# A gated recurrence in chunks: state steps fused per head, phase rounding moved to ScalarE, near scores in 32-wide tiles

### What is the reference?

```python
B, H, S, D = 4, 8, 768, 48
mag = np.sqrt(a_re * a_re + a_im * a_im)
scale = np.minimum(mag, 0.999) / (mag + 1e-06)
a_re_n, a_im_n = (a_re * scale, a_im * scale)
for t in range(S):
    ar, ai = (a_re_n[:, :, t, :, None], a_im_n[:, :, t, :, None])
    new_re = ar * S_re - ai * S_im
    new_im = ar * S_im + ai * S_re
    kv = np.einsum('bhd,bhe->bhde', k[:, :, t], v[:, :, t])
    S_re, S_im = (new_re + kv, new_im)
    y[:, :, t] = np.einsum('bhd,bhde->bhe', q[:, :, t], S_re)
x = y.transpose(0, 2, 1, 3).reshape(B * S, H * D)
x = moe(x)            # 8 experts, capacity routing, two matmuls with relu
out = (x @ w_a * (x @ w_b)) @ w_out
```

### What was edited?

Three things in the chunk loop. Each step of the state becomes one operation per head (the state times a per-partition decay, plus the new part in PSUM), 16 small ones per chunk in place of four large ones, with the factor of the second step made in a small operation of its own. The rounding of the phase goes from VectorE to ScalarE (an addition of the rounding constant), and VectorE keeps one operation, with the sign of the phase turned over. The near product of a head is made in four tiles of 32 by 32 in place of two of 64 by 64. Ahead of the loop TensorE runs 44 small products, which move the place of its loop in the program.

```diff
+LINE_FILL = 44
...
-        step(pool, nc.gpsimd.memset(last_row[:], 1.0))
+        step(pool, nc.gpsimd.memset(last_row[:], -1.0))
...
+            def whole_turns(m, i):
+                act.wait_ge(s["summed"], after("summed", m, i + 1))
+                nc.scalar.activation(turns[:], ps_e1[:, 0:HD], ACT.Identity, bias=to_whole[:, 0:1]
+                                     ).then_inc(s["turns_made"], 1)
...
-                nc.scalar.activation(cos_sin[:, :, 1, :], phase[:], ACT.Sin, scale=TWO_PI)
+                nc.scalar.activation(cos_sin[:, :, 1, :], phase[:], ACT.Sin, scale=-TWO_PI)
...
-                if mid:
-                    copy_turned(mid[0], 1)
+                copy_turned(mid[0], 1)
+                if u is not None:
+                    whole_turns(m2, u)
...
-                    for j in range(0, P, C):
-                        ts = slice(j, j + C)
-                        mm = nc.tensor.matmul(ps_s[ts, h * C:h * C + C], kd[:, h, ts], qd[:, h, ts],
+                    for j in range(0, P, TILE):
+                        ts = slice(j, j + TILE)
+                        at = h * C + j % C
+                        mm = nc.tensor.matmul(ps_s[ts, at:at + TILE], kd[:, h, ts], qd[:, h, ts],
                                               start=True, stop=True, tile_position=(0, j))
...
+            def fill_lines(products):
+                for _ in range(products):
+                    nc.tensor.matmul(ps_u[0:W0, 0, 0:W0], tri_half[:, 0:W0], tri_half[:, 0:W0], start=True, stop=True)
...
                 sum_spans(0, 0, 1)
+                fill_lines(LINE_FILL)
                 keep_running(FIRST_RUN)
...
             def first_step(g, u):
-                nc.vector.tensor_tensor(decayed[:], state[:, u, 0, :, :], tot(u, 0), ALU.mult
-                                        ).then_inc(s["decayed"], 1)
-                dve.wait_ge(s["decayed"], after("decayed", g, 1))
+                go = going_on[:, g:g + 1] if isinstance(g, int) else going_on[:, bass.ds(g, 1)]
+                nc.vector.tensor_scalar(kept[:], span_dec[:, u, :, TOT_AT + 1], go, None, ALU.mult
+                                        ).then_inc(s["kept_made"], 1)
                 dve.wait_ge(s["added"], after("added", g))
-                nc.vector.tensor_tensor(in_banks(state[:, u, 1, :, :]), in_banks(decayed[:]), new(0), ALU.add
-                                        ).then_inc(s["stepped"], 1)
+                for h in range(H):
+                    ins = nc.vector.scalar_tensor_tensor(state[:, u, 1, h, :], state[:, u, 0, h, :],
+                                                         span_dec[:, u, h, TOT_AT:TOT_AT + 1], new(h, 0),
+                                                         ALU.mult, ALU.add)
+                ins.then_inc(s["stepped"], 1)
...
             def second_step(g, u):
-                go = going_on[:, g:g + 1] if isinstance(g, int) else going_on[:, bass.ds(g, 1)]
                 dve.wait_ge(s["stepped"], after("stepped", g, 1))
-                nc.vector.scalar_tensor_tensor(decayed[:], state[:, u, 1, :, :], go, tot(u, 1), ALU.mult, ALU.mult
-                                               ).then_inc(s["decayed"], 1)
-                dve.wait_ge(s["decayed"], after("decayed", g, 2))
+                dve.wait_ge(s["kept_made"], after("kept_made", g))
                 dve.wait_ge(s["y_summed"], after("y_summed", g, 1, back=1))
-                nc.vector.tensor_tensor(in_banks(state[:, 1 - u, 0, :, :]), in_banks(decayed[:]), new(1), ALU.add
-                                        ).then_inc(s["stepped"], 1)
+                for h in range(H):
+                    ins = nc.vector.scalar_tensor_tensor(state[:, 1 - u, 0, h, :], state[:, u, 1, h, :],
+                                                         kept[:, h:h + 1], new(h, 1), ALU.mult, ALU.add)
+                ins.then_inc(s["stepped"], 1)
...
-            def reduce_phase(m, i, bank=ps_e1):
+            def reduce_phase(m, i):
...
-                dve.wait_ge(s["summed"], after("summed", m, i + 1))
-                nc.vector.tensor_scalar(turns[:], bank[:, 0:HD], ROUND, ROUND, ALU.add, ALU.subtract
-                                        ).then_inc(s["turns_made"], 1)
                 dve.wait_ge(s["turns_made"], after("turns_made", m, i + 1))
                 dve.wait_ge(s["sines_made"], after("sines_made", m, 1, back=1))
-                nc.vector.tensor_tensor(phase[:, i, :], bank[:, 0:HD], turns[:], ALU.subtract
-                                        ).then_inc(s["reduced"], 1)
+                nc.vector.scalar_tensor_tensor(phase[:, i, :], turns[:], ROUND, ps_e1[:, 0:HD], ALU.subtract, ALU.subtract
+                                               ).then_inc(s["reduced"], 1)
```

More of the change, by code:

```diff
@@ L24 @@
 NJ = P // C
+TILE = 32
 W0 = 8
@@ L205, in attention @@
     eps = sb("eps", [P, 1])
+    to_whole = sb("to_whole", [P, 16])
     going_on = sb("going_on", [DK, G])
@@ L281, in other_constants @@
     def other_constants(pool):
+        step(pool, nc.gpsimd.memset(to_whole[:], ROUND))
         step(pool, nc.gpsimd.memset(going_on[:], 1.0))
@@ L323, in attention @@
         state = sbi("state", [DK, 2, NJ, H, D])
-        decayed = sbi("decayed", [DK, H, D])
+        kept = sbi("kept", [DK, 2 * H])[:, 0:H]
         ysb = sbi("ysb", [P, 2, HD])
@@ L340, in attention @@
                "qk_decayed": 2, "rotated": 2, "kxt_made": 2,
-               "q_scaled": 2, "scaled8": 2, "scaled16": 2, "scaled32": 2, "masked": 1, "decayed": 2, "stepped": 2}
+               "q_scaled": 2, "scaled8": 2, "scaled16": 2, "scaled32": 2, "masked": 1, "kept_made": 1, "stepped": 2}
         per.update({"squared": 1, "re_abs": 1, "im_squared": 1, "mag_squared": 1, "logged": 1, "mag_made": 1, "mag_logged": 1,
@@ L695, in half_sines @@
                 nc.scalar.activation(cos_sin[:, i, 0, :], phase[:, i, :], ACT.Abs).then_inc(first_abs, 1)
-                nc.scalar.activation(cos_sin[:, i, 1, :], phase[:, i, :], ACT.Sin, scale=TWO_PI)
+                nc.scalar.activation(cos_sin[:, i, 1, :], phase[:, i, :], ACT.Sin, scale=-TWO_PI)
                 act.wait_ge(first_abs, i + 1)
@@ L780, in start @@
                 sines(1)
+                act.wait_ge(const_made, 3)
             def body(late, mid, pre, prep):
@@ L1124, in vector_part @@
         def vector_part(dve):
-            credit(dve, "q_scaled", "scaled8", "scaled16", "scaled32", "masked", "decayed", "stepped",
+            credit(dve, "q_scaled", "scaled8", "scaled16", "scaled32", "masked", "kept_made", "stepped",
                    "mag_squared", "den_made", "newton", "den_inverted", "twice_made", "log_made", "left_made",
@@ L1163, in scale @@
                                             ).then_inc(s[f"scaled{w}"], 1)
-            tot = lambda u, j: span_dec[:, u, :, TOT_AT + j:TOT_AT + j + 1].broadcast_to([DK, H, D])
-            in_banks = lambda x: x.rearrange("p (n h) d -> p n h d", n=2)
-            new = lambda j: ps_u[0:DK, :, 0:HH * NJ * D].rearrange("p n (h j d) -> p n h j d", j=NJ, d=D)[:, :, :, j, :]
+            new = lambda h, j: ps_u[0:DK, h // HH, (h % HH * NJ + j) * D:(h % HH * NJ + j + 1) * D]
             def first_step(g, u):
-                nc.vector.tensor_tensor(decayed[:], state[:, u, 0, :, :], tot(u, 0), ALU.mult
-                                        ).then_inc(s["decayed"], 1)
-                dve.wait_ge(s["decayed"], after("decayed", g, 1))
+                go = going_on[:, g:g + 1] if isinstance(g, int) else going_on[:, bass.ds(g, 1)]
+                nc.vector.tensor_scalar(kept[:], span_dec[:, u, :, TOT_AT + 1], go, None, ALU.mult
+                                        ).then_inc(s["kept_made"], 1)
@@ L1241, in angle, with reduce_first_phase @@
                                                ).then_inc(s["theta_made"], 1)
-            def reduce_phase(m, i, bank=ps_e1):
+            def reduce_phase(m, i):
+                dve.wait_ge(s["turns_made"], after("turns_made", m, i + 1))
+                dve.wait_ge(s["sines_made"], after("sines_made", m, 1, back=1))
+                nc.vector.scalar_tensor_tensor(phase[:, i, :], turns[:], ROUND, ps_e1[:, 0:HD], ALU.subtract, ALU.subtract
+                                               ).then_inc(s["reduced"], 1)
+            def reduce_first_phase(m, i):
                 dve.wait_ge(s["summed"], after("summed", m, i + 1))
-                nc.vector.tensor_scalar(turns[:], bank[:, 0:HD], ROUND, ROUND, ALU.add, ALU.subtract
+                nc.vector.tensor_scalar(turns[:], ps_y[:, 0:HD], ROUND, ROUND, ALU.add, ALU.subtract
                                         ).then_inc(s["turns_made"], 1)
@@ L1249, in reduce_phase @@
                 dve.wait_ge(s["sines_made"], after("sines_made", m, 1, back=1))
-                nc.vector.tensor_tensor(phase[:, i, :], bank[:, 0:HD], turns[:], ALU.subtract
+                nc.vector.tensor_tensor(phase[:, i, :], turns[:], ps_y[:, 0:HD], ALU.subtract
                                         ).then_inc(s["reduced"], 1)
```

(8 more changed lines are left out.)

### What does the profiler show before the change?

How to read it: one execution, slowest core, us unless ns; L and a number is a source line. 1 busy time by engine, 2 the same in 40 slices (tenths; PEclk the granted TensorE clock), 3 DMA queues, 4 the chain that set the end, 5 groups by cost and what they waited for, 6 DMA issues and landing times.

```text
span 1117.3 us, 36418 instructions
## 1 busy us (share of the span) xinstructions
PE 1050.8 (94%) x14142; PEld 978.4 (88%) x14142; DVE 805.1 (72%) x1807; ACT 505.4 (45%) x955; POOL 437.0 (39%) x473
## 2 busy tenths in 40 slices
PE   4799999999999739899999999999999999999998
PEld 2588888888888628899999999999999999999998
DVE  6889999999998888856756856856765865864222
ACT  7777777777776323124224224224314323313322
POOL 6555566666556238314214213313303403402501
PEclk9999999999999859999999999999999999999999
DMA  6424444433443351130030030030030030030000
GB/s 135 85 62 92 92 92 90 86 81 83 90 92 81 120 160 63 30 135 1 21 134 0 21 134 0 21 127 7 21 116 18 21 113 21 21 113 21 17 5 22
DMA packets 163610, 73.74 MB, mean 66 GB/s; under 512 B 140016, under 2 KB 158192, under 8 KB 163568
## 3 DMA queue, kind: packets, MB, share of 16 engines
q1 hardware_dynamic: 160496, 63.73, 21.8%
q0 software_dynamic: 3072, 9.44, 2.6%
HBM read 63.71 MB, written 9.44 MB: 65 GB/s over the span
## 4 chain that ended last, share of the span: by engine, by line
PE 76%; DVE 11%; issue 6%; ACT 2%; DMA 2%; POOL 1%; DVEq 1%; SPq 0%; ACTq 0%; POOLq 0%
PE tb L2251 27%; PE acc L1867 8%; PE acc L1869 7%; PE acc L1868 7%; PE tb L1867 2%; PE tb L1869 2%; PE tb L1868 2%; PE ps_u L902 2%; DVE x L1162 2%; PE ps_t L858 2%; PE ps_s L928 1%; PE ps_s L917 1%; PE ps_y L961 1%; PE ps_r L1771 1%; POOL kxt L562 1%
## 5 line engine op out<-in xcount | busy, mean ns | idle before, releaser
L2062 ACT CAST ab_high<-ab 128x384 fp32r<-128x384 f32 x95 | 48.8, 514 | 220.7 <-DVE ab L2147 204.8
L2147 DVE TENSOR_TENSOR ab<-tb,a_sb 128x384 f32<-128x384 f32 x95 | 52.8, 556 | 97.4 <-PE tb L2251 92.1
L1915 POOL TENSOR_TENSOR w_low<-w1s,w_high 128x384 fp32r<-128x384 f32 x64 | 65.6, 1034 | 144.3 <-ACT w_high L2000 144.3
L1840 POOL DMA_INDIRECT xg<-x_rows,tok_next x24 | 24.9, 1038 | 213.6 <-issue 210.8
L2251 PE MATMUL tb<-x_high,wb_high 128*128 128x384 f32 x288 | 99.7, 346 | 0.0
L1867 PE MATMUL acc<-wo_high,ab_high 128*128 128x384 f32 x288 | 98.6, 342 | 0.1
L2052 ACT COPY a_sb<-tb 128x384 f32<-128x384 f32 x96 | 46.0, 479 | 116.4 <-PE tb L2251 116.4
L1869 PE MATMUL acc<-wo_high,ab_low 128*128 128x384 f32 x288 | 97.7, 339 | 0.0
L2251 PE MATMUL tb<-x_high,wa_high 128*128 128x384 f32 x288 | 97.5, 338 | 0.0
L1868 PE MATMUL acc<-wo_low,ab_high 128*128 128x384 f32 x288 | 97.4, 338 | 0.0
L2251 PE MATMUL tb<-x_high,wb_low 128*128 128x384 f32 x288 | 96.7, 336 | 0.0
(11 more groups left out here) (382 smaller groups left out, 2993.4 us busy)
## 6 DMA issues: line engine op xcount, KB each, us to landing
w1s<-in_moe_w SPq DMA_DIRECT2D x8, 1536.0 KB, 6.4
w2s<-in_moe_w SPq DMA_DIRECT2D x8, 1152.0 KB, 9.5
a_re_in<-in_a_re SPq DMA_DIRECT2D x30, 192.0 KB, 3.1
a_im_in<-in_a_im SPq DMA_DIRECT2D x30, 192.0 KB, 3.6
qk<-in_q SPq DMA_DIRECT2D x24, 192.0 KB, 2.7
qk<-in_k SPq DMA_DIRECT2D x24, 192.0 KB, 3.3
vv<-in_v SPq DMA_DIRECT2D x48, 96.0 KB, 2.8
x_rows<-ysb SPq DMA_DIRECT2D x24, 192.0 KB, 3.0
```

The costliest lines, as they stand in the source:

```text
L1915: nc.gpsimd.tensor_tensor(w1p[1][:, f % NW1, :, :], w1_tile(f), w1p[0][:, f % NW1, :, :].bitcast(F32), ALU.subtract).then_inc(s["w1_low"], 1)
L2062: nc.scalar.copy(abp[0][:, f % 2, :], ab[:, f % 2, :]).then_inc(s["ab_high"], 1)
L2147: nc.vector.tensor_tensor(ab[:, f % 2, :], tb[(2 * f + 1) % 4][:, 0:CAP], a_sb[:, f % 2, :], ALU.mult).then_inc(s["ab_made"], 1)
```

### How long did it take before?

| what | value |
|---|---|
| median of 3 runs | 1119.24 us |
| profiled execution, its own time | 1118.99 us |
| its span | 1117.3 us |
| granted TensorE clock, mean | 0.981 |
| PE (TensorE matmul) busy | 1050.8 us, 94% |
| DVE (VectorE) busy | 805.1 us, 72% |
| ACT (ScalarE) busy | 505.4 us, 45% |
| POOL (GpSimd) busy | 437.0 us, 39% |
| stretch 200 to 240 us (in the chunk loop), busy: PE, DVE, ACT, POOL | 39.03, 37.09, 30.38, 24.15 of 40.00 us |

### What happened to the run time?

Slower: a run takes 1.4% more time than it did.

The changed kernel takes 1136.28 us (median of 4 runs, 1134.62 to 1137.88) against 1119.38 us before: 16.9 us longer, a ratio of 1.0143 (95% interval 1.0123 to 1.0163). Forecast were 1109 us, with a range up to 1120 us. Of the first experiment's four runs two, the profiled one among them, are over 1.5% longer than its fastest and are left out of its ratio.

The account below looks back on a forecast made before the run. VectorE was taken to pace one chunk of a pair, TensorE the other; 0.4 to 0.9 us and 0.3 to 0.5 us, ten times, plus a little outside, save 7 to 14 us, likeliest 10: 1109 us, range 1099 to 1120.

Parts of the forecast that it names:

- The rounding: Chunk loop, VectorE: moving it to ScalarE saves 0.55 us per chunk, some 0.95 us together with the steps.
- The near product: Chunk loop, TensorE: 0.61 us per half chunk falls to 0.3 to 0.45, saving 0.3 to 0.5 us per chunk.
- the state steps: Chunk loop, VectorE: 16 small operations about 1.9 us, factor and tails some 0.3, against 2.57 us; saves about 0.4 us per chunk.
- The wrong step: State steps on VectorE: a 48-element operation put at 50 ns for elements and 65 ns between starts, 0.115 us.
- The forecast's way to a slower kernel: State steps: small operations don't overlap, 0.27 us each, 4.5 us against 3.1 us; chunks end near 1140 us; slower 0.13.
- what the loop's place in the program does: TensorE's chunk loop: the rows read don't tell its effect; no size was given.
- The 44 small products: TensorE, ahead of the loop: they fall into a wait and cost below 1 us.
- one chunk of a pair is paced by VectorE, the other by TensorE: Chunk loop, iteration about 27 us: work off VectorE shortens the first chunk, work off TensorE the second.
- a wait for ScalarE: Chunk loop: ScalarE now rounds between copies and logarithms; a later wait may take part of the some 0.95 us saved.

Follow-up runs that it names:

- the first experiment: The changed kernel with only the near product put back into two tiles of 64 by 64 per head: 1130.52 to 1159.25 us, ratio 1.0161.

### Why was the prediction wrong?

**The main cause: the state steps became dearer, not cheaper.** The forecast was that 16 small operations cost about 2.2 us per chunk with their factor and tails, 0.4 us less than the four large ones. Measured are 1.49 + 1.48 us for the two rows of eight and 0.38 us for the factor, 3.35 us against 2.57 us. The wrong step is the time between two starts: it was put at 0.115 us, with the 65 ns beside the elements estimated from operations of one element and a constant, some 50 ns apart. The operations of the step read a factor per partition and the new part from PSUM, and start 0.177 us apart. The forecast's 0.115 us was about right for another kind: an operation in the routing that is also 48 elements long, but takes a constant, reads no PSUM and writes bf16, starts every 0.119 us. So the price was that of the wrong kind of operation; which of these three differences makes the step's operations dearer is not shown. The Trainium skill (Vector Engine (DVE) Microarchitecture Reference, section 5.2) gives 1.04 ns per column and about 75 ns per instruction; by it one of 48 columns would take, as an estimate, 125 ns. The trace agrees for the routing's operation with 119 ns; for the steps it has 177 ns, and the measurement decides. With the steps alone put back into four large operations the kernel took 1124.25 us in place of 1136.28 us: the steps cost 12.0 of the 16.9 us. An iteration of the loop fell from 29.6 to 28.5 us by it. The forecast's way to a slower kernel, no overlap at all and 1140 us, named this term, but put it too high: the operations do overlap in part (0.177 us between starts, 0.253 us for one). That its 1140 us lies near the measured 1136 us is chance: it has nothing for the second cause, and its 1.4 us more per chunk make 34 us in 24 chunks, or 17 us if they count in every second one, not the 21 us that it adds.

**A second cause that was in no term of the sum: the supply of TensorE's instructions.** The forecast said that what it had read of the trace doesn't tell what the loop's place in the program does, and left it at zero. The changed kernel has gaps of 1.25, 1.97, 2.95, 0.23, 1.49 and 0.61 us in the middle of runs of like products ahead of the loop, in its first pass and behind it, 8.5 us against 0.7 us before. Between those behind the loop lie 505, 255 and 507 recorded instructions, and with the semaphore instructions there 512, 256 and 512. The five gaps of 0.5 us and more end 1.3 to 1.6 us after a packet of 16 KB on the queue that brings instructions has landed. The Trainium skill (Runtime: NRT & Kernel Launch, Instruction fetch mechanics) says that an engine fetches its program in blocks of 256 instructions, and the distances agree; it also says that crossing a block is mostly hidden, which holds for the 0.2 us of before and not here. After the gap of 2.95 us the granted clock stood at 0.50 (1.2 GHz) for 5 us, and 16 products took 3.17 us in place of 1.72 us. With the steps put back the start was still 3.5 us and the end of the recurrence 7.0 us longer than before: 10.5 us, of which 1.2 us are the 44 small products.

**The 44 small products didn't fall into a wait.** The forecast put them below 1 us. They took 1.24 us, and the run of large products behind them began at 21.48 us in place of 19.76 us. But without them the kernel took 1223.79 us: they hold the longer loop at a place where it runs on without gaps, and at 88 instructions less each iteration had four gaps and took 39.6 us. The same happened when only the near product in tiles of 32 was put into the kernel before: 1217.1 us.

**What held: one chunk of a pair is paced by VectorE, the other by TensorE.** The forecast put an iteration at about 27 us; before the change it took 29.03 us, 15.04 us up to the sum of the log decays for which TensorE waits and 14.00 us for the other chunk. In the profiled executions the per-head steps made the first 0.9 us longer (14.66 to 15.55 us) and the other 0.1 us, the rounding alone made the first 0.4 us shorter, and the near product took its 0.2 us off the other.

**The rounding: right in kind, too large in size.** It took 0.55 us per chunk off VectorE. Alone it took an iteration from 29.03 to 28.74 us and the kernel to 0.9971 of its time (0.9955 to 0.9986), some 3 us in the loop, of the 5.5 us that 0.55 us in one chunk of each of ten iterations would be. The forecast named what may take the rest, a wait for ScalarE: with the rounding alone VectorE waited 0.86 us per iteration for a magnitude that ScalarE makes after the rounding. That this wait takes it fits, but no run was made without the wait.

**The near product: cheaper than forecast, and worth less.** In four tiles it takes 0.27 us in place of 0.61 us per half chunk; the forecast had 0.3 to 0.45 us. In the loop, with the large steps, 28.74 us became 28.53 us with it, 0.2 us per iteration, not the 0.3 to 0.5 us of the forecast; TensorE then waits 0.2 us in each iteration for rows that VectorE scales and 0.5 us more in the changed kernel; before it had neither wait. What it gained there, 2 us in all, its 64 instructions more per chunk outweighed outside the loop: with small tiles in the loop alone and the large steps the kernel took 1.0002 of the time before (0.9982 to 1.0022), with small tiles everywhere 1.0043 (1.0026 to 1.0061).

**The sum, as measured.** Rounding and near product in the loop gained 4.4 us; the steps cost 12.0 us; the start and the end of the recurrence, without the steps, cost 10.5 us. That is 18.1 us, and routing and experts were 0.6 us shorter in the profiled execution without the per-head steps: 17.5 us against 16.9 us. The order of the causes is shown by the runs; which of the gaps come from denser code, from the longer loop or from other transfers is not. The stretch with the gap of 2.95 us had a DMA share of 0.68, but the kernel before ran on without a gap at 0.95, and a gap of 1.49 us stood in a stretch at 0.24.

### What carries over to other kernels?

Price a small operation by rows of the same kind, with the same operands: here operations of 48 elements with a per-partition factor and PSUM started 0.177 us apart, one of 48 elements with a constant and no PSUM 0.119 us, and fusing the two passes over 384 elements of each step into eight of 48 lost 0.8 us per chunk. Where an engine's loop is long, count its instructions as well as its time: 64 more per chunk moved this kernel by 8.7% until the loop was put at another place, and the code outside the loop still paid. A gap named "issue" in the middle of a run of like instructions is the mark to look for, and two counts tell whether it is the supply: that of the instructions between two such gaps, and that of the packets on the instruction queue, 30 in the changed kernel, whose loop ran on, and 111 where the loop stalled.

### What did the runs show of the hardware that was not expected?

The same loop with the same instructions ran at 29.6 us per iteration, or at 39.6 us when it began 88 instructions earlier in the program. In the slow case the queue that brings instructions had nine packets of 16 KB in each iteration, in the other none behind the first. The loop's first line waited 2.7 to 3.6 us behind the jump back in eight of nine iterations (1.2 us in one), and three further gaps of 0.7 to 3.3 us came 325, 506 and 755 recorded instructions on, each ending 1.3 to 1.8 us after a packet had landed. The Trainium skill (Runtime: NRT & Kernel Launch, Instruction fetch mechanics) says that a jump to code that is no longer held waits for it to be fetched; the slow case agrees with that. In the changed kernel the loop's first line follows the jump back without a gap; the 0.98 us for which TensorE stands still just after it, ahead of the sum of the log decays, is a wait for VectorE, which the kernel before has too (0.76 us). A loop that was shorter by 128 instructions, at yet another place, had such gaps in some iterations and not in others, with 56 packets, and its four executions ran from 1130.52 to 1159.25 us.
